# Routed experts: the next expert's weight split cut into eight parts on ScalarE and VectorE, between the steps of an expert's first tile

## The diff under test

The split of expert e+1's weights is cut into eight parts of 128x1024, four of w1 and four of w2. ACT makes every high and DVE every low. In the tile, two parts stand ahead of the hidden values' first step, one behind it, and five behind the tile's second half. POOL splits only in expert 0's w1 (four highs and two lows, DVE the other two lows), and in the tiles only scatters the output. The loads of expert 1's weights wait for expert 0's w1 to be split (and raw1's for expert 0's w2), no longer for the sorting of all rows (sorted_out).

```diff
--- before.py
+++ after.py
@@ -242,11 +242,10 @@
     sorted_out = sem("sorted_out")
     wr1_in = [sem(f"wr1_in{i}") for i in range(2)]
     wr2_in = [sem(f"wr2_in{i}") for i in range(2)]
-    wr1_hi = sem("wr1_hi")
-    wr1_split_a = sem("wr1_split_a")
-    wr1_split_b = sem("wr1_split_b")
-    wr2_hi = sem("wr2_hi")
-    wr2_split = sem("wr2_split")
+    wr_hi = sem("wr_hi")
+    wr_lo = sem("wr_lo")
+    wr0_hi = sem("wr0_hi")
+    wr0_lo = sem("wr0_lo")
     xs_in = sem("xs_in")
     xs_turned = sem("xs_turned")
     xs_hi = sem("xs_hi")
@@ -344,6 +343,16 @@
         with eng.Fori(1, PAIRS // 2) as it:
             for par in range(2):
                 body(it * 2 + par, par)
+
+    PARTS = 8
+    raw_w1 = raw0[:, :, :].rearrange("p (t a) f -> p t (a f)", a=2)
+
+    def weight_part(par, i):
+
+        t = slice(i % DT, i % DT + 1) if i < DT else slice(2 * (i - DT), 2 * (i - DT) + 2)
+        if i < DT:
+            return raw_w1[:, t, :], w1_hi[par][:, t, :], w1_lo[par][:, t, :]
+        return raw1[:, t, :], w2_hi[par][:, t, :], w2_lo[par][:, t, :]
 
     def for_routed(eng, expert):
 
@@ -425,21 +434,21 @@
                 load_half(e, hf)
 
         def load_routed(e, first=False):
-            w1_raw = raw0[:, :, :].rearrange("p (t a) f -> p t (a f)", a=2)
             for h in range(2):
                 if not first:
-                    wait_apart(sp, (wr1_split_a, wr1_split_b)[h], e)
+
+                    wait_apart(sp, wr_lo, PARTS * e - PARTS + 2 * h + 2)
                 t = slice(h * DT // 2, (h + 1) * DT // 2)
-                sp.dma_start(w1_raw[:, t, :], w1rv[e, :, t, :]).then_inc(wr1_in[h], 16)
+                sp.dma_start(raw_w1[:, t, :], w1rv[e, :, t, :]).then_inc(wr1_in[h], 16)
             for h in range(2):
                 if not first:
-                    wait_apart(sp, wr2_split, 2 * e - 1 + h)
+                    wait_apart(sp, wr_lo, PARTS * e - PARTS // 2 + 2 * h + 2)
                 t = slice(h * FT, (h + 1) * FT)
                 sp.dma_start(raw1[:, t, :], w2rv[e, :, t, :]).then_inc(wr2_in[h], 16)
 
         sp.wait_ge(w_split, 2 * E)
         load_routed(0, True)
-        sp.wait_ge(sorted_out, 16 * TT)
+        sp.wait_ge(wr0_lo, DT)
         with sp.Fori(1, ER) as e:
             load_routed(e)
 
@@ -550,20 +559,17 @@
                 pool.wait_ge(y_ready, TT * (e * 2 + hf - 1))
                 split_half(e, hf)
 
-        def split_w1(e, par):
-
-            src = raw0[:, :, :].rearrange("p (t a) f -> p t (a f)", a=2)
-            for h in range(2):
-                wait_apart(pool, wr1_in[h], 16 * (e + 1))
-                t = slice(h * DT // 2, (h + 1) * DT // 2)
-                g_.tensor_scalar(w1_hi[par][:, t, :], src[:, t, :], 1.0, 1.0, ALU.mult, ALU.mult).then_inc(wr1_hi, 1)
-            pool.wait_ge(wr1_hi, 2 * (e + 1))
-            if isinstance(e, int) and e == 0:
+        pool.wait_ge(y_ready, 2 * E * TT)
+        for i in range(DT):
+            src, hi, lo = weight_part(0, i)
+            pool.wait_ge(wr1_in[i // 2], 16)
+            g_.tensor_scalar(hi, src, 1.0, 1.0, ALU.mult, ALU.mult).then_inc(wr0_hi, 1)
+            if i < 2:
+                continue
+            pool.wait_ge(wr0_hi, i + 1)
+            if i == 2:
                 pool.wait_ge(logits, TT)
-            g_.tensor_tensor(w1_lo[par][:, t, :], src[:, t, :], w1_hi[par][:, t, :].bitcast(F32), ALU.subtract).then_inc(wr1_split_b, 1)
-
-        pool.wait_ge(y_ready, 2 * E * TT)
-        split_w1(0, 0)
+            g_.tensor_tensor(lo, src, hi.bitcast(F32), ALU.subtract).then_inc(wr0_lo, 1)
 
 
         pool.wait_ge(filled, 16 * (SLOTS - 1))
@@ -574,9 +580,7 @@
             pool.indirect_dma_start(out=sorted_x[:, :], out_offset=bass.IndirectOffsetOnAxis(ap=slot[:, t:t + 1], axis=0),
                                     in_=y1[:, t, :], in_offset=None).then_inc(sorted_out, 16)
 
-        def tile(s, parts):
-            for part in parts:
-                part()
+        def tile(s, _):
             wait_apart(pool, out_written, s * 16 + 16)
             pool.sem_inc(rows_free, 1)
             pool.wait_ge(yr_scaled, s + 1)
@@ -587,10 +591,7 @@
                                     oob_is_err=False).then_inc(out_written, 16)
 
         def expert(e, par, more):
-            if more:
-                a = pool.value_load(tile_at[0:1, bass.ds(e, 1)], min_val=0, max_val=MOST)
-                wait_apart(pool, yr, a + 1)
-            routed_tiles(pool, e, tile, [lambda: split_w1(e + 1, 1 - par)] if more else ())
+            routed_tiles(pool, e, tile)
 
         for_routed(pool, expert)
         end = pool.value_load(tile_at[0:1, ER:ER + 1], min_val=TT, max_val=MOST)
@@ -689,11 +690,11 @@
         a_.activation(rs[6][:, :], rs[4][:, :], ACT.Exp, scale=-1.0).then_inc(gates_exp, 1)
 
 
-        def split_w2(e, par, half):
-
-            act.wait_ge(wr2_in[half], 16 * (e + 1))
-            t = slice(half * FT, (half + 1) * FT)
-            a_.activation(w2_hi[par][:, t, :], raw1[:, t, :], ACT.Copy).then_inc(wr2_hi, 1)
+        def part_hi(e, par, i):
+
+            src, hi, _ = weight_part(par, i)
+            act.wait_ge((wr1_in if i < DT else wr2_in)[i % DT // 2], 16 * (e + 1))
+            a_.activation(hi, src, ACT.Copy).then_inc(wr_hi, 1)
 
         def load_rows(s):
 
@@ -709,18 +710,26 @@
             act.wait_ge(xs_turned, s + 1)
             a_.activation(xst_hi[:, :, :], ps[:, 5, :].rearrange("p (t c) -> p t c", c=P), ACT.Copy).then_inc(xs_hi, 1)
 
+        def hidden_relu(s, j):
+            act.wait_ge(hr, s * 2 + j + 1)
+            a_.activation(hs[:, j * HF:(j + 1) * HF], ps[:, j, :], ACT.Relu).then_inc(hr_relu, 1)
+
+        def hidden_hi_r(s, j):
+            act.wait_ge(hr_turned, s * 2 + j + 1)
+            a_.activation(hst_hi[:, j * FT:(j + 1) * FT, :], ps[:, 2 + j, :].rearrange("p (t c) -> p t c", c=P), ACT.Copy).then_inc(hr_hi, 1)
+
         def tile(s, parts):
-            for j in range(2):
-                act.wait_ge(hr, s * 2 + j + 1)
-                a_.activation(hs[:, j * HF:(j + 1) * HF], ps[:, j, :], ACT.Relu).then_inc(hr_relu, 1)
-                if j == 0:
-                    act.wait_ge(hr_turned, s * 2 + 1)
-                    a_.activation(hst_hi[:, 0:FT, :], ps[:, 2, :].rearrange("p (t c) -> p t c", c=P), ACT.Copy).then_inc(hr_hi, 1)
+            for part in parts[0:2]:
+                part()
+            hidden_relu(s, 0)
+            for part in parts[2:3]:
+                part()
+            hidden_hi_r(s, 0)
+            hidden_relu(s, 1)
             turn_tile(s + 1)
-            act.wait_ge(hr_turned, s * 2 + 2)
-            a_.activation(hst_hi[:, FT:2 * FT, :], ps[:, 3, :].rearrange("p (t c) -> p t c", c=P), ACT.Copy).then_inc(hr_hi, 1)
+            hidden_hi_r(s, 1)
             load_rows(s + 2)
-            for part in parts:
+            for part in parts[3:]:
                 part()
             act.wait_ge(yr, s + 2)
             act.wait_ge(meta_moved, s + 1)
@@ -730,11 +739,14 @@
             if more:
                 a = act.value_load(tile_at[0:1, bass.ds(e, 1)], min_val=0, max_val=MOST)
                 wait_apart(act, yr, a + 1)
-            routed_tiles(act, e, tile, [lambda: split_w2(e + 1, 1 - par, 0),
-                                        lambda: split_w2(e + 1, 1 - par, 1)] if more else ())
-
-        split_w2(0, 0, 0)
-        split_w2(0, 0, 1)
+            routed_tiles(act, e, tile, [lambda i=i: part_hi(e + 1, 1 - par, i) for i in range(PARTS)] if more else ())
+
+        for i in range(DT, PARTS):
+            src, hi, _ = weight_part(0, i)
+            act.wait_ge(wr2_in[i % DT // 2], 16)
+            a_.activation(hi, src, ACT.Copy).then_inc(wr_hi, 1)
+        act.wait_ge(wr_hi, DT)
+        act.sem_inc(wr_hi, DT)
         act.wait_ge(sorted_out, 16 * TT)
         load_rows(0)
         turn_tile(0)
@@ -976,18 +988,10 @@
         v_.reciprocal(y1[:, :, DM], rs[3][:, :]).then_inc(slots_ready, 1)
 
 
-        def split_w1(e, par):
-
-            dve.wait_ge(wr1_hi, 2 * e + 1)
-            t = slice(0, DT // 2)
-            v_.tensor_tensor(w1_lo[par][:, t, :], raw0[:, :, :].rearrange("p (t a) f -> p t (a f)", a=2)[:, t, :],
-                             w1_hi[par][:, t, :].bitcast(F32), ALU.subtract).then_inc(wr1_split_a, 1)
-
-        def split_w2(e, par, half):
-            dve.wait_ge(wr2_hi, e * 2 + half + 1)
-            t = slice(half * FT, (half + 1) * FT)
-            v_.tensor_tensor(w2_lo[par][:, t, :], raw1[:, t, :], w2_hi[par][:, t, :].bitcast(F32),
-                             ALU.subtract).then_inc(wr2_split, 1)
+        def part_lo(e, par, i):
+            src, hi, lo = weight_part(par, i)
+            dve.wait_ge(wr_hi, PARTS * e + i + 1)
+            v_.tensor_tensor(lo, src, hi.bitcast(F32), ALU.subtract).then_inc(wr_lo, 1)
 
         def turn_tile(s):
             dve.wait_ge(xs_hi, s + 1)
@@ -1004,30 +1008,35 @@
                              hst_hi[:, j * FT:(j + 1) * FT, :].bitcast(F32), ALU.subtract).then_inc(hr_lo, 1)
 
```

(33 more changed lines are left out.)

## The computation

```python
def _moe2_ref(x, w_gate, w_output_gate, w1, w2):        # N, D, E, F = 1536, 512, 8, 1024
    logits = x @ w_gate
    e_idx = np.argmax(logits, axis=1)
    ...                                                 # gate_w: softmax weight, eom: sigmoid output gate
    for e in range(E):
        mask = e_idx == e
        h = np.maximum(x[mask] @ w1[e], 0.0)
        ye = h @ w2[e]
        out[mask] = gate_w[mask, None] * eom[mask, e, None] * ye
    return out
```

## Baseline

| | |
|---|---|
| time, median of 3 runs | 964.73 us (964.41 to 964.89) |
| the profiled execution's span | 966.3 us |
| PE busy in the span | 867.8 us (90%) |
| DVE / ACT / POOL busy | 353.1 / 239.8 / 278.8 us |
| share of PE in the chain that ended last | 76% |
| 770 to 790 us: PE / DVE / ACT / POOL busy, of 20 us | 16.47 / 14.10 / 7.88 / 11.77 |
| 790 to 810 us: the same | 19.50 / 4.54 / 5.25 / 1.00 |

### One profiled run, no edit

The page is one execution under the profiler, slowest core; times in us unless marked ns, Lnnn a source line. Parts: engine busy times, 40 slices in busy tenths (PEclk is TensorE's granted clock), DMA queues, the critical chain, the costliest instruction groups (busy, mean ns, idle before and its releaser), DMA issues.

```text
span 966.3 us, 13727 instructions
## 1 busy us (share of the span) xinstructions
PE 867.8 (90%) x4576; PEld 733.9 (76%) x4577; DVE 353.1 (37%) x740; ACT 239.8 (25%) x519; POOL 278.8 (29%) x222
## 2 busy tenths in 40 slices
PE   5988869999999999999999999999509988988886
PEld 3555549898989999998989898999407766766665
DVE  6465642222222222222222222222425162464660
ACT  3666741011111111110101111121304232343331
POOL 4454575032050050140310500000354233244540
PEclk9999979999999999999999999999759999989888
DMA  9444765002002020020000040000058160553621
GB/s 214 96 95 95 184 212 192 0 1 87 0 2 85 0 87 0 0 87 0 0 0 0 17 157 0 1 1 1 1 191 309 66 206 32 206 185 121 228 78 42
DMA packets 80131, 79.24 MB, mean 82 GB/s; under 512 B 53278, under 2 KB 53278, under 8 KB 80096
## 3 DMA queue, kind: packets, MB, share of 16 engines
q1 hardware_dynamic: 75408, 67.74, 23.0%
q0 software_dynamic: 2240, 6.58, 1.8%
q10 hardware_dynamic: 2448, 4.49, 1.4%
HBM read 66.94 MB, written 12.65 MB: 82 GB/s over the span
## 4 chain that ended last, share of the span: by engine, by line
PE 76%; DVE 6%; issue 6%; POOL 4%; DMA 3%; ACT 2%; SPq 1%; POOLq 1%; DVEq 0%; ACTq 0%
PE ps L1160 28%; PE ps L1172 27%; PE ps L1266 7%; PE ps L1256 5%; PE ps L1062 2%; DMA qk<-in_k_dram 2%; DVE meta_mid L1012 2%; PE ps L1046 1%; PE ps L1086 1%; POOL w_hi L559 1%; POOL sorted_x L574 1%; PE ps L1072 1%; PE ps L1204 1%; PE ps L1245 1%; POOL w_lo L504 1%
## 5 line engine op out<-in xcount | busy, mean ns | idle before, releaser
L1160 PE MATMUL ps<-xt_hi,w_hi 128*128 (+1 forms) x512 | 172.9, 338 | 3.7 <-DVEq L911 3.7
L666 ACT ACTIVATE ht_hi<-ps 128x384 fp32r<-128x384 f32 x128 | 62.9, 491 | 455.1 <-PE ps L1160 455.1
L1160 PE MATMUL ps<-xt_hi,w_lo 128*128 (+1 forms) x512 | 172.6, 337 | 0.0
L1160 PE MATMUL ps<-xt_lo,w_hi 128*128 (+1 forms) x512 | 172.6, 337 | 0.0
L1172 PE MATMUL ps<-w_hi,ht_hi 128*128 128x512 f32 x384 | 150.9, 393 | 0.0
L1172 PE MATMUL ps<-w_lo,ht_hi 128*128 128x512 f32 x384 | 150.4, 392 | 0.0
L1172 PE MATMUL ps<-w_hi,ht_lo 128*128 128x512 f32 x384 | 149.4, 389 | 0.0
L927 DVE SCALAR_TENSOR_TENSOR ht_lo<-ps,ht_hi 128x384 fp32r<-128x384 f32 x128 | 71.3, 557 | 200.6 <-ACT ht_hi L666 200.6
L934 DVE SCALAR_TENSOR_TENSOR y<-ps,pn,y 128x512 f32 x96 | 72.1, 751 | 196.5 <-PE ps L1172 196.5
L540 POOL TENSOR_SCALAR w_hi<-raw 128x4096 fp32r<-128x4096 f32 x7 | 25.6, 3654 | 319.2 <-PE ps L1172 315.4
L1160 PEld LDWEIGHTS ps<-xt_hi,w_hi 128*128 128x128 f32 x512 | 97.0, 189 | 5.3 <-issue 4.1
(11 more groups left out here) (146 smaller groups left out, 1161.6 us busy)
## 6 DMA issues: line engine op xcount, KB each, us to landing
raw<-in_moe_w_dram SPq DMA_DIRECT2D x48, 1024.0 KB, 5.9
sorted_x<-fill SPq DMA_DIRECT2D x20, 258.0 KB, 4.1
xs<-sorted_x ACTq DMA_DIRECT2D x17, 258.0 KB, 3.1
qk<-in_k_dram SPq DMA_DIRECT2D x16, 192.0 KB, 3.5
qk<-in_q_dram SPq DMA_DIRECT2D x16, 192.0 KB, 3.9
v_own<-in_v_dram SPq DMA_DIRECT2D x16, 192.0 KB, 2.9
v_near<-in_v_dram SPq DMA_DIRECT2D x16, 120.0 KB, 2.9
v_near<-in_v_dram SPq DMA_DIRECT2D x16, 40.0 KB, 2.9
```

Of the source, the lines that this page charges most:

```text
L666: a_.activation(ht_hi[:, f, :], ps[:, f % 2, 0:CH], ACT.Relu).then_inc(h_hi, 1)
L1160: last = t_.matmul(ps[:, f % 2, 0:CH], w[hf][:, d, fc], x[:, xc], start=(d == 0 and z == 0), stop=(d == DT - 1 and z == 2))
```

## Timing with the edit

The kernel now needs 2.8% less time.

| | before | after |
|---|---|---|
| time, median | 964.57 us (4 runs) | 936.3 us (934.08 to 940.05, 4 runs) |
| profiled span | 966.3 us | 938.4 us |
| PE / DVE / ACT / POOL busy | 867.8 / 353.1 / 239.8 / 278.8 us | 854.9 / 341.2 / 266.6 / 206.0 us |

The ratio is 0.972 (95% interval 0.9679 to 0.976): faster by 28 us. The profiled executions took 967.95 and 940.05 us, 3 to 4 us more than the medians, so what follows compares trace with trace.

The account below looks back on a forecast made before the run. Routed tiles follow one another on PE, each expert's first tile being slow. Six first tiles save 28 us, expert 0's 1 to 2, and earlier loads cost 1 to 2: 28 us less, 937 us, 80% between 929 and 949.

Parts of the forecast that it names:

- a w1 low of 3.97 us ahead of VectorE's hidden low: In an expert's first tile, PE waits for hidden low parts queued on DVE behind this subtraction, itself waiting for POOL's high.
- GpSimd (POOL) and VectorE slow each other: In the first tiles, the two engines' weight work was said to lengthen when side by side; the change takes POOL out.
- a sign of the contention: DVE's 128x2 copy, 3.38 us beside POOL's 6.54 us subtraction, cited to show that POOL and DVE slow each other.
- The first tiles: First tiles of six experts: about 14.3 us each in place of 18.9, saving about 4.7 us each, 28 us.
- The wait for the ReLU behind two weight parts: First tiles: two of ACT's parts ahead of the first ReLU make PE wait an estimated 1 to 1.5 us.
- 0.95 and 1.14: Predicted us per weight part on ACT and on DVE, taken as half of 1909 and 2288 ns.
- the one tile that the estimate took: One expert's first tile before the change, 18.9 us against 13.0 for the later tile behind it: 5.9 us excess.
- the slow w2 matmuls (8.54 us, not 5.61): First tile: PE's 24 w2 matmuls after the idle time, read as running at a lower granted clock.
- The strongest way to be slower: Parts ahead of the ReLU lower PE's clock, 3 us per first tile; late weights; scatter held up 5 us: about 968 us.
- the last parts run into the next tile harmlessly: Tile's end: the five last parts, 5.7 us on DVE, fit beside the w2 matmuls and spill over without harm.
- Expert 0's first tile: Start of the routed tiles: starts at a low clock anyway, so it saves only 1 to 2 us.
- The earlier loads: Before the routed tiles: loads of expert 1's weights collide with the sorting scatter and may cost 1 to 2 us.

## Looking back

### Why the prediction was right, and where its terms were off

**The outcome and its cause.** The prediction was 937 us with a range of 929 to 949, and the kernel took 936.3. The main cause is that TensorE (PE) no longer waits, within the first tile of an expert, for VectorE's (DVE's) low part of the hidden values. That wait was 22.4 us in total over six first tiles, and the matmuls behind it lost almost all of another 14.9 us to a lower granted clock; with both gone, and some 6 us of new waits and gaps in their place, the six tiles took 84.0 us and not 115.1. The wait had two sources, each of which hid the other. Moving VectorE's weight subtractions behind the tile's own work, and nothing else, saved 8.5 us; taking GpSimd's subtraction away, and nothing else, saved 4.3; both edits together, with GpSimd still making the high parts of w1, saved 24.7 us where the whole change saved 28, with intervals that overlap. The two are not additive because with either left in, one wait of 3.0 to 3.7 us stood in each first tile (19.4 and 20.4 us in all), and PE ran slower behind it.

**The chain behind the wait.** The prediction put the wait down to a w1 low of 3.97 us ahead of VectorE's hidden low, and said that GpSimd (POOL) and VectorE slow each other. Both hold. With the w1 low moved away, a VectorE copy of 128x2 elements took 4.59 us, until GpSimd's subtraction of 4.65 us had ended; with the subtraction gone, the same copy took 0.15. The prediction named the copy as a sign of the contention and did not say that it alone keeps the wait alive; in the kernel before, PE had the w2 matmuls of the first half to do beside it and waited at most 0.4 us for the second hidden low. The Trainium skill, "GPSIMD Engine Reference", section 1 "Specifications", says that GpSimd's SBUF interfaces are shared with VectorE, with contention for VectorE instructions in a 2-port mode or with two SBUF inputs. The traces agree: the weight subtraction with two SBUF inputs took 3.97 us in place of 2.28 where GpSimd's second high copy ran for its first 1.8 us, while the hidden low, which reads one input from PSUM, took 0.68 us beside GpSimd's 6.5 us subtraction.

**The first tiles: the mechanism right, the term a little small.** Predicted were 14.3 us each and 28 us saved over six; measured were 84.0 us for six (14.0 each) where there had been 115.1, 31.1 us saved. The wait for the ReLU behind two weight parts was estimated at 1 to 1.5 us and was 0.40 to 1.04, 0.7 on average, although a part took longer than half of the 128x2048 instruction: 1.05 us on ScalarE and 1.22 on VectorE, where 0.95 and 1.14 were put down. The average before was also 19.2 us and not the 18.9 of the one tile that the estimate took, since the three experts of a single tile took 19.6 each.

**The clock.** The prediction read the slow w2 matmuls (8.54 us, not 5.61) as a lower clock. The rows show it: PE worked 1.50 of 4.80 us, then was granted half clock, 1.2 GHz, for 5.7 us; in the kernel after it keeps 2.4 GHz in all six first tiles. The tile that was read was a costly one: the lower clock cost 2.9 us there, and 2.1 and 1.9 in the first tiles of the two experts before it. The strongest way to be slower assumed 3 us of half clock in every first tile. With four weight parts ahead of the ReLU, PE waited up to 2.9 us and the kernel took 957.1 us, 21 us more than with two; the clock fell in five of six first tiles and cost 1.2 to 1.3 us in each, some 6 us, beside 11.9 us of longer waits, so most of the loss was the wait itself. That way to be slower was real, and two parts ahead are on the safe side of it. The Trainium skill, "TensorE: Matmul & The Clock Gate", section "What's actually happening", says that the idle state is the throttled one and that activity releases the throttle; the fall after the 3.05 us wait agrees with it, but in the kernel with four parts a wait of 2.91 us left the clock at 1.0 where one of 2.48 us had lowered it, so that the length of one wait alone doesn't decide it.

**What could run late.** The prediction said that the last parts run into the next tile harmlessly. That is true of 128x1024 parts and was a closer thing than it sounded. With parts twice as large on the same engines the kernel took 944.0 us: experts of one tile took 48.5 us for three, and 42.3 with the small parts, since the next expert's w1 low was complete only after PE had ended the tile. With GpSimd making the highs in halves, and VectorE's subtractions all at the end, it was 49.3. So the fine parts, with the third of them set right behind the first ReLU, earn some 6 us in the three experts of one tile; which of the two, size or place, earns it was not tried apart. In experts with more tiles the coarse split, late on VectorE, even gave 12.97 us a first tile, where the change has 13.8 to 14.2.

**The terms at the start, both off.** Expert 0's first tile was to save 1 to 2 us and saved 0.2 (15.57 to 15.38): its excess over a later tile was mostly the low clock of its w1 matmuls, granted at 0.66 of full speed before and 0.64 after (18 matmuls in 6.44 us, then 6.61, where they take 4.21 at full clock), which the change doesn't touch. The earlier loads were to cost 1 to 2 us beside the scatter and cost more: the last scatter landed in 6.62 us, not 2.73. With the loads held back until the sorting was done it landed in 2.73 again, and the stretch from the first scatter to the first routed matmul was 3.9 us shorter, with nothing lost later. The times of the two kernels, 936.3 and 934.5 us, have overlapping intervals, so as a whole this gain is shown in the traces and is not certain in the times. From trace to trace the first routed matmul came 3.1 us later than before. These two misses, 1 to 2 us each, cancel by luck the 3 us that the first tiles gave more than was forecast, which is why the sum was so near.

**What stays open.** Why a wait of 2.48 us brought a fall in clock in one first tile and one of 2.91 us none in another is not settled, nor why the matmuls behind waits of 3 to 4 us lost 1.9 us in one first tile of the kernel before and 2.9 in another. Nor was it tried what the late, coarse order would give in experts of several tiles together with the fine parts in experts of one.

### What to carry to other kernels

When an engine's in-order queue holds both the work that TensorE waits for next and work for later, put the later work behind, in pieces whose last one still ends in the shortest case (here an expert of one tile). Look for every source of one wait before pricing any of them: here the wait stayed when either was removed, and only both edits together gave back 24.7 us where the single ones gave 8.5 and 4.3. Hold a prefetch back while a transfer on the critical path is in flight: 4 MB of early loads delayed the last scatter by 3.9 us and no later wait became shorter.

### What the runs showed of the hardware

A VectorE copy of 128x2 elements took 4.59 us beside a GpSimd subtraction of 4.65 us, and 0.15 us without one. GpSimd's subtraction took 6.56 us where it began 2.05 us ahead of the end of VectorE's weight subtraction, and 4.65 us where it did not. In these rows the engines take turns by whole instructions, so a tiny one can pay for a large one; VectorE's 0.68 us for a hidden low, read in part from PSUM, did not change beside GpSimd. ScalarE took 2.6 us from the start of the scaled output (862.95) to its first weight part (865.51) in an expert of one tile; the output takes 0.69 of it, and of the rest 1.29 us are three register loads of the tile numbers in its queue. And a wait of 3 to 4 us on TensorE was followed by 1.9 to 2.9 us lost to slower matmuls in the kernel before, while waits of 2.5 to 2.9 us cost 1.2 to 1.3 us in five first tiles of another kernel and nothing in a sixth, so that the price of a fall in clock has to be read from the stretch behind it.
